# Set places for GpSimd's sixteen pieces of the second MLP's weights in a fused attention and two-MLP kernel

## The diff under test

The sixteen pieces each get a place at which GpSimd may begin them: a unit or a step of an output stage that TensorE has reached. The first begins in the output stage of pass 0, twelve at units 0, 4 and 8 of passes 1 to 4, and three at steps 0, 8 and 16 of the output stage of pass 4. Three waits come with it: the second MLP's first ring load waits for the eight input pieces and its first load of output weights for the rest; VectorE's first sum over tiles of the second MLP's first pass waits for all splits; and its tile 6 of that pass waits for all stores.

```diff
--- before.py
+++ after.py
@@ -42,6 +42,10 @@
 
 SIDE = (0, 1, 11)
 POOLED = (2, 3, 4, 5, 6, 7, 8, 9, 10, 12, 13, 14, 15, 16, 17)
+
+PIECE_BEGINS = (("out", 0, 0), ("unit", 1, 0), ("unit", 1, 4), ("unit", 1, 8), ("unit", 2, 0), ("unit", 2, 4), ("unit", 2, 8),
+                ("unit", 3, 0), ("unit", 3, 4), ("unit", 3, 8), ("unit", 4, 0), ("unit", 4, 4), ("unit", 4, 8),
+                ("out", 4, 0), ("out", 4, 8), ("out", 4, 16))
 
 MADE_0 = 12
 MADE_1 = 4 * len(POOLED)
@@ -563,9 +567,10 @@
                         for at in range(max(last - 2, 0), last + 1):
                             _, done, used = prep_buffer(at)
                             sp.wait_ge(done, DMA * (used + 1))
-                elif p == MLP1 and n == 0:
+                elif p == MLP1 and n in (0, 2 * n_units(p)):
+                    ready = 8 if n == 0 else PIECES - PIECES_1
                     for b in range(2):
-                        sp.wait_ge(prep2_stored[b], DMA * 7 * (PIECES - PIECES_1) // 2)
+                        sp.wait_ge(prep2_stored[b], DMA * 7 * ready // 2)
                 if n < 2 * n_units(p):
                     w, first = (w2_in if second(p) else w1_in), 4 * (n % 2)
                     src = w[n // 2, :, first:min(first + 4, 7), :, :].rearrange("p i l n -> p (i l n)")
@@ -728,8 +733,13 @@
             for piece in (*POOLED, *range(PIECES_1, PIECES)):
                 if turn(piece) == MADE_0 // 4:
                     pool.wait_ge(val_done, C1)
+                if piece >= PIECES_1:
+                    stage, p, at = PIECE_BEGINS[piece - PIECES_1]
+                    if stage == "unit":
+                        pool.wait_ge(product_done, product(p, at, order(p)[0]))
+                    else:
+                        pool.wait_ge(k_pair_done, k_pairs(p, at))
                 if piece == PIECES_1:
-                    pool.wait_ge(product_done, product(1, 2, 1))
                     pool.wait_ge(kept_in_stored, DMA * 12 * len(KEPT))
                     pool.wait_ge(kept_out_stored, DMA * 6 * len(KEPT))
                     pool.wait_ge(prep_split, MADE_1)
@@ -1620,6 +1630,9 @@
                     dve.wait_ge(split_lo_ready, last_k_pair(p - 1))
                     if p == MLP1:
                         dve.wait_ge(y_stored[1], DMA * p)
+                if p == MLP1 and m == 6:
+                    for b in range(2):
+                        dve.wait_ge(prep2_stored[b], DMA * 7 * (PIECES - PIECES_1) // 2)
                 dve.tensor_tensor(g2[:, 0:4:3, m, :], h1[:, :, :], r1[:, :, :], op=ALU.max).then_inc(g1_ready, 1)
 
             def act21(p, m):
@@ -1647,6 +1660,8 @@
                 dve.wait_ge(g21_ready, tiles(p, 2 * kp + 1))
                 if p and kp == 0:
                     dve.wait_ge(y_stored[1], DMA * p)
+                if p == MLP1 and kp == 0:
+                    dve.wait_ge(prep_split, MADE)
                 dve.tensor_tensor(s3_of(p)[:, two, :], g[:, 0, two, :], g[:, 2, two, :], op=ALU.subtract).then_inc(s3_ready, 1)
                 dve.wait_ge(s3_ready, tile_pairs(p, kp))
                 dve.tensor_tensor(g[:, 2, two, :], g[:, 2, two, :], g[:, 3, two, :], op=ALU.add).then_inc(s1_ready, 1)
```

## The program it belongs to

```python
def _moe_ref(x, w_gate, w_val, w_out) -> np.ndarray:    # d_model 512, d_ff 1536
    gate = 1.0 / (1.0 + np.exp(-(x @ w_gate)))
    val = x @ w_val
    return (gate * val @ w_out).astype(np.float32)

def _moe2_ref(x, w_in, w_out) -> np.ndarray:            # d_model 512, d_ff 2048
    h = x @ w_in
    beta = 1.0
    neg = h <= -beta
    pos = h >= beta
    g = np.where(pos, h, np.where(neg, 0.0, (h + beta) ** 2 / (4.0 * beta)))
    return (g @ w_out).astype(np.float32)
```

## Baseline

| | |
|---|---|
| time, median of 3 runs | 1625.44 us (1617.81 to 1626.23) |
| span of the profiled execution | 1622.0 us |
| TensorE matmuls (PE) | 1594.9 us busy, 98% |
| VectorE (DVE) | 1128.7 us busy, 70% |
| ScalarE (ACT) | 787.9 us busy, 49% |
| GpSimd (POOL) | 506.9 us busy, 31% |
| memory | 302 GB/s on average |

### Profiler output for the unedited kernel

One profiled execution on the slowest core, in us unless ns is written; L12 is line 12 of the kernel. 1 busy time (PEld: TensorE's weight loads), 2 busy tenths in 40 slices (PEclk: granted clock), 3 DMA queues, 4 the chain that ended last, 5 costly groups with the idle time before them and its releaser, 6 DMA issues.

```text
span 1622.0 us, 29174 instructions
## 1 busy us (share of the span) xinstructions
PE 1594.9 (98%) x11174; PEld 1564.5 (96%) x11174; DVE 1128.7 (70%) x1612; ACT 787.9 (49%) x1269; POOL 506.9 (31%) x722
## 2 busy tenths in 40 slices
PE   8999999999999999999999999999999999999999
PEld 7899999999999999999989999999999999999999
DVE  5745666856695776769447579589578688588585
ACT  2322344544453444445224475565575575565563
POOL 7888934014675566566552000000000000000000
PEclk9999999999999999999999999999999999999999
DMA  8989899799899999989988877778778778878775
GB/s 304 312 295 326 300 336 360 270 307 348 316 337 371 353 325 330 370 302 317 362 313 300 279 291 280 265 288 285 256 301 280 275 297 276 284 288 262 254 287 171
DMA packets 135593, 489.50 MB, mean 302 GB/s; under 512 B 14240, under 2 KB 55968, under 8 KB 106400
## 3 DMA queue, kind: packets, MB, share of 16 engines
q1 hardware_dynamic: 106240, 417.24, 73.3%
q0 software_dynamic: 12032, 37.76, 6.1%
q10 hardware_dynamic: 17184, 32.64, 5.6%
HBM read 406.32 MB, written 81.26 MB: 301 GB/s over the span
## 4 chain that ended last, share of the span: by engine, by line
PE 86%; DVE 8%; DMA 3%; issue 2%; ACT 1%; ACTq 0%; DVEq 0%
PE banks L905 16%; PE banks L907 15%; PE banks L906 15%; PE banks L927 10%; PE banks L929 10%; PE banks L928 10%; DVE split_lo L1672 2%; PE banks L789 2%; PE banks L791 1%; PE banks L790 1%; DMA ring<-w_in_split 1%; PE banks L759 1%; PE banks L780 1%; PE banks L768 1%; DVE combo_lo L1554 1%
## 5 line engine op out<-in xcount | busy, mean ns | idle before, releaser
L905 PE MATMUL banks<-combo_hi,ring 128*128 128x384 f32 x1512 | 513.6, 340 | 6.6 <-DMA ring<-w_in_split 5.0
L907 PE MATMUL banks<-combo_hi,ring 128*128 128x384 f32 x1512 | 506.6, 335 | 0.0
L906 PE MATMUL banks<-combo_lo,ring 128*128 128x384 f32 x1512 | 506.3, 335 | 0.0
L927 PE MATMUL banks<-split_hi,ring 128*128 128x384 f32 x1092 | 366.4, 335 | 5.3 <-DVE split_lo L1672 5.1
L929 PE MATMUL banks<-split_hi,ring 128*128 128x384 f32 x1092 | 365.0, 334 | 0.0
L928 PE MATMUL banks<-split_lo,ring 128*128 128x384 f32 x1092 | 364.9, 334 | 0.0
L905 PEld LDWEIGHTS banks<-combo_hi,ring 128*128 128x128 f32 x1512 | 284.6, 188 | 10.7 <-DMA ring<-w_in_split 6.3
L906 PEld LDWEIGHTS banks<-combo_lo,ring 128*128 128x128 f32 x1512 | 284.7, 188 | 0.0
L907 PEld LDWEIGHTS banks<-combo_hi,ring 128*128 128x128 f32 x1512 | 284.5, 188 | 0.0
L1194 ACT ACTIVATE chain<-banks 128x384 f32<-128x384 f32 x324 | 157.4, 488 | 252.9 <-PE banks L907 251.6
L1672 DVE TENSOR_TENSOR split_lo<-g,split_hi 128x768 fp32r<-128x768 f32 x234 | 236.4, 1015 | 35.6 <-ACT split_hi L1271 34.3
(11 more groups left out here) (134 smaller groups left out, 2112.7 us busy)
## 6 DMA issues: line engine op xcount, KB each, us to landing
ring<-w_out_split SPq DMA_DIRECT2D x119, 1024.0 KB, 5.8
ring<-w_in_split SPq DMA_DIRECT2D x108, 1024.0 KB, 6.3
ring<-w_in_split SPq DMA_DIRECT2D x108, 768.0 KB, 7.9
ring<-w_out_split SPq DMA_DIRECT2D x35, 512.0 KB, 5.8
tile_in<-q_k_dram ACTq DMA_DIRECT2D x43, 384.0 KB, 6.8
w_in_split<-weights SPq DMA_DIRECT2D x36, 256.0 KB, 4.2
x_raw<-x_scratch SPq DMA_DIRECT2D x6, 1536.0 KB, 8.9
out_dram<-y SPq DMA_DIRECT2D x23, 384.0 KB, 6.3
```

Of the source, the lines that this page charges most:

```text
L905: pe.matmul(ps, w_lo, hi, start=first and k == 0, stop=False, skip_group_check=more)
L906: pe.matmul(ps, w_hi, lo, start=False, stop=False, skip_group_check=more)
L907: last = pe.matmul(ps, w_hi, hi, start=False, stop=k == 1, skip_group_check=more)
L927: pe.matmul(ps[:, j, :], w_lo, hi, start=first and k == 0, stop=False, skip_group_check=more)
```

## A guess before measuring

TensorE was taken to bound the kernel, busy 98% of the span, with VectorE setting the pace where the change acts. Terms -9.4 + 2 + 3.5 + 2 = -1.9 us, with 3 us of ring waits -5 us: 1620.5 us, range 1608 to 1636.

## Measured

New time over old: 1.0081, so slower.

The changed kernel takes 1634.25 us (median of 6 runs, 1629.97 to 1641.79) against 1620.07 us for the kernel before beside it (median of 6 too; the three runs given above are among them). The ratio is 1.0081, 95% interval 1.0061 to 1.0101, so it is slower by 0.8%. Beside a second group of runs the ratio was 1.0069 (1.0055 to 1.0083).

The account below looks back on a forecast made before the run.

Parts of the forecast that it names:

- Freeing three output stages: Output stages of passes 1 to 3: without GpSimd they lose 10.4 us, less 1 for overrunning pieces, so 9.4 us go.
- One piece in the first pass, three in the last: Output stages of passes 0 and 4: GpSimd's pieces put there cost about 2 us and about 3.5 us.
- Half a stage: Output stage of pass 0: its one piece loses about 2 us, reckoned as half a stage.
- The new wait: Second MLP's first sum over tiles waits for all splits: VectorE stands 8 us, TensorE has work to about 949, priced 2 us.
- Three microseconds of ring waits to be won back: Early in pass 4: of TensorE's 5.0 us of ring-load waits, 3 us, with the clock fallen behind them, are won.
- A piece takes 27 to 29 us "mostly for its seven stores": GpSimd's pieces: each takes 29.0 and 26.7 us, mostly for seven stores through two buffers.
- The other side: Pieces take 31 us, last ends near 963, TensorE stands 14 us, clock falls: 1637 us; slower by over 0.5%: 0.19.

## Afterwards

### Why the prediction was wrong

The time moved the other way. The prediction summed to 5 us faster (-9.4 for three freed output stages, +2 and +3.5 for the pieces put into two others, +2 for a new wait, -3 for ring waits). The kernel became 14.2 us slower (1620.07 to 1634.25 us, ratio 1.0081). The main cause is GpSimd's last three pieces of weights, put into the last output stage of the first MLP. With them left out the kernel took 1614.7 us, 0.4% less than the kernel before. They cost 19.6 us, in two halves:

- 8 to 10 us are the new wait of VectorE for the last split. With that wait one or two sums later and all else as changed, the kernel took 1624.7 and 1624.5 us. TensorE's longest idle stretch, 7.5 to 13.1 us in three profiles of the changed kernel, was gone.
- About 10 us are crowding. GpSimd's operations slowed VectorE's in the output stage (53 to 54 us in place of 49.4; 49.6 with these operations cut to two columns). Its stores delayed the store on which the second MLP's start depends: 10.3 to 12.1 us to VectorE's next operation, in place of 8.0 to 8.5, and 9.1 with GpSimd's stores cut. The second effect is shown in kind; how much of the time it holds is shown only in part.

In one pair of profiles whose spans differ by 14.2 us too, the terms read: freed stages -11.2, the two stages worked in +7.0, the start of the second MLP +16.0, the rest +2.4. Against my terms of -9.4, +5.5, +2 and -3, the start of the second MLP makes 14.0 of the 19.1 us of error.

Point by point:

**Freeing three output stages: right.** I expected 10.4 us less 1. They went from 54.2, 52.9 and 52.3 us to 49.4 each, 11.2 us in the pair of profiles taken together, and 10.2 us against the first profile. The cause was right as well: with GpSimd's operations cut to two columns, a worked-in stage took 49.6 us, and with its stores cut it stayed at 54.1.

**One piece in the first pass, three in the last: near.** Priced at 2 and 3.5 us, they cost 3.4 and 3.6 to 4.0. "Half a stage" was wrong for the first. It lay in the first 34 us of its stage, two thirds of it. With GpSimd beginning in the last third of a stage and going on from there, four of five output stages took 49.4 to 50.9 us.

**The new wait, priced at 2 us: this is the step that failed.** The wait was seen, and its places nearly right. The pieces' end was forecast near 950 us and came at 951.6 to 958.4; VectorE reached the wait at 944 us where I had 942; TensorE ran out at 950.9 where I had 949. What I left out is what follows a stall. VectorE needs 5.4 us after the last split until the bank that TensorE wants is free, so even a last split at 950 us would have left TensorE standing for 4.5 us (950 + 5.4 - 950.9). And the clock falls. In the third profile of the changed kernel the two stalls and the clock behind each read so:

```profile
934.67 0.69 PE L915 MATMUL banks<-combo_hi,ring 128*128 128x384 f32 x1 [5.29 <-ACT chain L1204]
...
958.70 0.69 PE L915 MATMUL banks<-combo_hi,ring 128*128 128x384 f32 x1 [7.61 <-ACT chain L1204]
```

```profile
core 0: us, PE busy (x) PEld busy (x) DVE busy (x) ACT busy (x) POOL busy (x), PEclk, DMA share, GB/s
955.20:962.10 6.90, 3.40 (x11) 3.40 (x12) 4.86 (x10) 3.71 (x6) 0.00 (x0) 0.51 0.42 173
931.30:938.20 6.90, 3.53 (x11) 3.54 (x12) 4.89 (x7) 3.71 (x6) 2.95 (x6) 0.51 0.51 204
```

Around each stall TensorE worked for some 3.5 us at half clock, which costs half of that, some 1.7 us. So this wait cost about 9.3 us there (7.6 and 1.7), as much as the runs with the wait moved say. The whole stretch between the two output stages was 69.9 us, 17.4 more than the 52.5 of later passes: 13.4 us of it TensorE stood, and the other 4.0 are nearly the two halves at low clock. My 2 us were for a stall that ended with VectorE's wait and left nothing behind.

**The store before it: left out.** Before the change TensorE stood 1.1 and 1.6 us until VectorE could go on behind the first MLP's last store. It stood 3.5, 4.2 and 5.3 us in the three profiles after. In the third, with the half clock, that is some 6 us where I had put nothing, more than the 2 us given to the whole start of the second MLP.

**Three microseconds of ring waits to be won back: not there.** I took them from one profile of the kernel before, in which TensorE stood 4.6 us for ring loads in the unit stage of the last pass and its clock fell. That stage took 89.4 us there (not the 86 that I counted with), and 83.5 us in a second profile of the same kernel, with one wait of 1.5 us. The changed kernel has 84.2 to 85.6 us, and waits of 1.9 to 2.3. A stall of one execution was booked as steady. I also put it down to the stores in the output stage before; but the change puts three pieces into this unit stage, and with their stores cut it took 81.6 us.

**A piece takes 27 to 29 us "mostly for its seven stores": wrong.** With the stores cut to 16 of 512 columns, the pieces in the last pass of the first MLP still took 22.2 to 25.5 us from first to last split, where they had taken 25.3 to 29.0. This did not change the forecast, which went by the time of a piece as measured.

**The other side: named rightly.** I said that the strongest way to slower was a standstill of 14 us at this wait with a fallen clock, and 1637 us. The kernel came to 1634, from the same place but by three parts (wait, clock, store). The flaw was to hang it on pieces that take 31 us each. The last three took 22 to 31 us and it came all the same, because the time from the last split to TensorE's next matmul had already used up the margin.

### What to carry to other kernels

Price a new wait by the time from its release to the moment at which the bounding engine has work again: the queue of the released engine comes on top, and on TensorE the slow clock behind the gap as well. Place a wait at the first operation that truly overwrites the guarded memory. One or two sums later was safe here, since GpSimd's input buffer begins behind the tiles that the first two sums write, and it won 8 to 10 us.

Work of a helper engine has a price by place. Here GpSimd was nearly free in the last third of an output stage (49.4 to 50.4 us, against 49.4 without it) and cost 3 to 5 us where it worked from a stage's start. Three pieces cost 2.6 to 4.0 us in the first MLP's last unit stage, which went when their stores were cut. In front of the last store that a new phase waits for, the gap grew by some 5 us. Before booking a stall as a gain, see that a second profile of the same kernel has it too.

### What the runs showed of the hardware that I had not expected

In the changed kernel, standstills of TensorE of 3.5 us (first profile) and 5.3 us (third) went with a granted clock of 0.66 in the 10 us around them (0.50 is the lower level), while one of 1.1 or 1.6 us, in the kernel before, left it at 1.00. In the first profile of the changed kernel, in and behind the standstill of 13.1 us, a whole 10 us window was at 0.50.

GpSimd's 256-column operations made VectorE's 768-column subtraction go from 952 to 1210 ns on average, and to 1576 ns in one group of three in the first profile of the changed kernel. Cutting stores and leaving the operations gave 1174 ns. GpSimd's own pace surprised me too: with its operations cut to two columns a piece still took 21.0 to 29.4 us in the last pass of the first MLP, and with its stores cut to 16 columns 22.2 to 25.5 us, against 25.3 to 29.0 us with both whole. Neither alone sets its pace.
